# Linear attention with two feed-forward layers: the attention keys of jobs 4 to 19 transposed by VectorE, and the low parts of weight tiles 3 to 15 made by GpSimd

**Profiler page.** One profiled execution on the slowest core, in us unless ns is written; L12 is line 12 of the kernel. 1 busy time (PEld: TensorE's weight loads), 2 busy tenths in 40 slices (PEclk: granted clock), 3 DMA queues, 4 the chain that ended last, 5 costly groups with the idle time before them and its releaser, 6 DMA issues.

```text
span 882.5 us, 16260 instructions
## 1 busy us (share of the span) xinstructions
PE 873.4 (99%) x6282; PEld 724.2 (82%) x6282; DVE 596.8 (68%) x1054; ACT 594.8 (67%) x1026; POOL 61.4 (7%) x71
## 2 busy tenths in 40 slices
PE   8999999999999999999999999999999999999998
PEld 7788888888888888888888888888888888888886
DVE  6978545455444444342244799999898898898886
ACT  6776564554546555544566887887887887877874
POOL 0222111111111111110000000000000000000000
PEclk9999999999999999999999999999999999999999
DMA  9654221122112111100232201101001001000101
GB/s 260 205 154 129 65 81 45 44 81 73 60 45 80 45 45 60 44 13 1 92 107 90 89 19 37 37 0 37 36 1 37 36 1 37 36 0 1 37 1 36
DMA packets 25088, 50.60 MB, mean 57 GB/s; under 512 B 2674, under 2 KB 3442, under 8 KB 25010
## 3 DMA queue, kind: packets, MB, share of 16 engines
q1 hardware_dynamic: 25010, 49.56, 17.8%
HBM read 40.11 MB, written 9.44 MB: 56 GB/s over the span
## 4 chain that ended last, share of the span: by engine, by line
PE 98%; DMA 1%; SPq 0%; issue 0%; ACT 0%; DVE 0%; ACTq 0%
PE ps L1074 45%; PE ps L1091 44%; PE ps L1048 2%; PE ps L1018 2%; PE ps L1044 2%; PE ps L996 1%; PE ps L1064 1%; DMA work<-fkq 1%; SPq L287 0%; PE ps L993 0%; PE ps L1002 0%; SPq L300 0%; DVE work L749 0%; ACT work L500 0%; ACT work L541 0%
## 5 line engine op out<-in xcount | busy, mean ns | idle before, releaser
L1074 PE MATMUL ps<-xs,w_hi 128*128 128x512 f32 x1152 | 359.1, 393 | 0.0
L1074 PEld LDWEIGHTS ps<-xs,w_hi 128*128 128x128 f32 x1152 | 213.0, 188 | 43.6 <-issue 0.2
L1091 PE MATMUL ps<-g_hi,w_lo 128*128 128x512 f32 x576 | 224.1, 389 | 0.0
L1074 PE MATMUL ps<-xs,w_lo 128*128 128x512 f32 x576 | 224.1, 389 | 0.0
L1091 PE MATMUL ps<-g_hi,w_hi 128*128 128x512 f32 x576 | 224.1, 389 | 0.0
L1091 PE MATMUL ps<-g_lo,w_hi 128*128 128x512 f32 x576 | 224.1, 389 | 0.0
L834 DVE TENSOR_TENSOR g_lo<-gb,g_hi 128x512 fp32r<-128x512 f32 x96 | 68.0, 708 | 214.4 <-ACT gb L567 214.4
L562 ACT ACTIVATE rb<-ps 128x512 f32<-128x512 f32 x96 | 57.3, 597 | 159.7 <-PE ps L1074 159.7
L1074 PEld LDWEIGHTS ps<-xs,w_lo 128*128 128x128 f32 x576 | 108.1, 188 | 22.7
L1091 PEld LDWEIGHTS ps<-g_lo,w_hi 128*128 128x128 f32 x576 | 108.1, 188 | 22.5
L1091 PEld LDWEIGHTS ps<-g_hi,w_lo 128*128 128x128 f32 x576 | 108.1, 188 | 22.4
(11 more groups left out here) (82 smaller groups left out, 747.6 us busy)
## 6 DMA issues: line engine op xcount, KB each, us to landing
work<-fkq SPq DMA_DIRECT2D x68, 224.0 KB, 3.4
stage<-w SPq DMA_DIRECT2D x24, 384.0 KB, 3.1
work<-v_tok SPq DMA_DIRECT2D x22, 256.0 KB, 3.7
x_scratch<-yo SPq DMA_DIRECT2D x6, 768.0 KB, 3.8
xs<-x_scratch SPq DMA_DIRECT2D x6, 768.0 KB, 4.8
out<-work SPq DMA_DIRECT2D x17, 256.0 KB, 2.1
yo<-w SPq DMA_DIRECT2D x8, 384.0 KB, 5.0
work<-f_tok SPq DMA_DIRECT2D x4, 224.0 KB, 3.7
```

Of the source, the lines that this page charges most:

```text
L1074: ins = nc.tensor.matmul(bank, w[:, f, k * P:(k + 1) * P], xs[:, half, part, k, :], start=k == 0 and i == 0, stop=k == KT - 1 and i == 2)
L1091: ins = nc.tensor.matmul(ps[:, 5 + d, :], w[:, f, cols], g[:, slot, :], start=f == 0 and i == 0, stop=f == NF - 1 and i == 2)
```

**Old kernel.**

| | us |
|---|---|
| median of 3 runs | 884.91 |
| lowest and highest | 884.63, 886.27 |
| span of the profiled execution | 882.5 |
| PE busy | 873.4 (99%) |
| PE weight loads busy | 724.2 (82%) |
| VectorE (DVE) busy | 596.8 (68%) |
| ScalarE (ACT) busy | 594.8 (67%) |
| GpSimd (POOL) busy | 61.4 (7%) |

**Task.**

```python
def reference(q, k, v, f_logit, moe_w_in, moe_w_out, moe2_w_in, moe2_w_out):
    # q, k, v, f_logit: (4, 8, 768, 48)
    f = 1.0 / (1.0 + np.exp(-f_logit))
    state = zeros((4, 8, 48, 48))
    for t in range(768):
        state = f[:, :, t, :, None] * state + einsum('bhd,bhe->bhde', k[:, :, t], v[:, :, t])
        y[:, :, t] = einsum('bhd,bhde->bhe', q[:, :, t], state)
    x = y.transpose(0, 2, 1, 3).reshape(3072, 384)
    h = x @ moe_w_in                      # (384, 2048)
    x = maximum(h, 0) ** 2 @ moe_w_out    # (2048, 384)
    h = x @ moe2_w_in
    g = h * tanh(where(h > 20, h, log1p(exp(minimum(h, 20)))))
    return g @ moe2_w_out
```

**Modification.** From job 4 on TensorE does not transpose keys any more. For jobs 4 to 19 VectorE transposes them with its own transpose of 32 by 32 blocks, four heads' blocks in one instruction and sixteen instructions a job, from `kt` straight into `ktT` in SBUF; quarter 3 of the 112 rows is widened to 32 rows (the rows above 112 are set to zero once by GpSimd), is written to columns 0 to 31, and is written first, as it overlaps another quarter's place. ScalarE's copy of the turned keys is gone for these jobs. The keys of jobs 20 to 23 are not transposed by anybody. GpSimd now subtracts for the low parts of weight tiles 3 to 15 in its iterations 0 to 12, behind a job's products where one falls into the iteration. Waits are adapted.

```diff
--- before.py
+++ after.py
@@ -54,6 +54,7 @@
     ROWS = [(0, GAP), (GAP, R)]
     VALUES = [(0, D), (DV - D, DV)]
     SPLIT = NF * (NCH - 1)
+    TURNED = B
     assert N == 512 and NF == 16 and DM == 3 * P and NJ == 24 and H == 8 and D == Q + Q // 2
 
     x1_d = nc.dram_tensor("x1_scratch", (DM, TOK), F32, kind="Internal").ap()
@@ -189,10 +190,10 @@
         def ps_h2(t):
             return ps[:, t % 5, :]
 
-        names = """set_up zeroed st_zeroed const_ready causal_ready
+        names = """set_up zeroed st_zeroed kt_zeroed const_ready causal_ready
             ft_exped ft_capped ft_logged sums_done m_ready
             exped inv_f scanned logged p_ready ends_kept kt_ready gp_ready qp_ready qt_ready pc_ready
-            kT_done kT_out a_done a_out y_done kv_done s_added s_ready
+            kT_done kT_out kT_over kT_turned a_done a_out y_done kv_done s_added s_ready
             mx_kept mx_out mx_in mx_reduced flag_ready
             fsel_zeroed f_set_up f_loaded f_ready fv_loaded fkv_ready fst_ready fw_ready fy_done fy_out
             fy_stored fx_in fx_hi fx_split fh_done fr_ready fwt_ready fg_hi fg_ready fg_used fo_out f2_stored
@@ -248,6 +249,14 @@
 
         def key_rows(j):
             return ktT[:, j % 2, :, :]
+
+        def key_block(j, quarter):
+
+            at = (Q * quarter + Q // 2) % R
+            return ktT[:, j % 2, :, at:at + Q]
+
+        def turned(j):
+            return TURNED <= j < NJ - B
 
         def v_rows(j):
             return gb[:, j - 2, :].rearrange("p (h c) -> p h c", c=DV) if j in (2, 3) else vb[:, j % 2, :, :]
@@ -466,12 +475,15 @@
                                     pattern=[[0, 2], [1, HC]], channel_multiplier=-1).then_inc(s_["const_ready"], 1)
             nc.gpsimd.affine_select(out=ident[:], in_=ident[:], compare_op=ALU.not_equal, fill=1.0, base=0,
                                     pattern=[[1, P]], channel_multiplier=-1).then_inc(s_["const_ready"], 1)
+            pool.wait_ge(s_["const_ready"], 4)
+            nc.gpsimd.memset(kt[3 * Q:P, :, :, :], 0.0).then_inc(s_["kt_zeroed"], 1)
 
 
             def decayed_keys(j):
                 pool.wait_ge(k_in[j % 2], 16 * (j // 2 + 1))
                 pool.wait_ge(s_["scanned"], j - B + 1)
-                pool.wait_ge(s_["kT_done"], j - 1)
+                pool.wait_ge(s_["kT_done"], min(j - 1, TURNED))
+                wait(pool, s_["kT_turned"], min(j - 1, NJ - B) - TURNED)
                 pool.wait_ge(s_["a_done"], j - 1)
                 k = halves(kt[0:R, j % 2, :, :])
                 m, raw = halves(mb[0:R, j % 2, :, :]), halves(kb[0:R, j % 2, :, :])
@@ -483,9 +495,22 @@
                 nc.gpsimd.tensor_tensor(eb[0:R, j % 2, :, :], mb[0:R, j % 2, :, :], pb[0:R, j % 2, :, :],
                                         ALU.mult).then_inc(s_["gp_ready"], 1)
 
-            for j in range(B, NJ):
-                decayed_keys(j)
-                residual(j)
+            def weights_lo(u):
+                if u == 3:
+                    pool.wait_ge(s_["w_split"], u)
+                pool.wait_ge(s_["w_hi_ready"], u + 1)
+                nc.gpsimd.tensor_tensor(w_lo[:, u % NF, :], w_stage(u)[1], w_hi[:, u % NF, :].bitcast(F32),
+                                        ALU.subtract).then_inc(s_["w_split"], 1)
+
+            def iteration(k):
+                if (j := job(k, -3, 0)) is not None:
+                    decayed_keys(j)
+                    residual(j)
+                if k < NF - 3:
+                    weights_lo(w_tile(k))
+
+            for k in range(SPLIT):
+                iteration(k)
 
         @block.scalar
         def _(act):
@@ -613,7 +638,7 @@
             def iteration(k):
                 if k % NF == 2 and NF < k < NT and k != SPLIT + 2:
                     x2_out(k // NF - 1)
-                if (j := job(k, 0, 0)) is not None:
+                if (j := job(k, 0, 0)) is not None and j < TURNED:
                     keys_out(j)
                 if (j := job(k, 1, -1)) is not None:
                     x1_hi(j)
@@ -738,6 +763,7 @@
             def first_keys(j):
                 dve.wait_ge(k_in[j % 2], 16 * (j // 2 + 1))
                 dve.wait_ge(s_["m_ready"], j + 1)
+                dve.wait_ge(s_["kt_zeroed"], 1)
                 wait(dve, s_["kT_done"], j - 1)
                 wait(dve, s_["a_done"], j - 1)
                 nc.vector.scalar_tensor_tensor(out=kt[0:R, j % 2, :, :], in0=mb[0:R, j % 2, :, :], scalar=BOUND,
@@ -774,6 +800,19 @@
                     nc.vector.tensor_tensor(new[lo:hi, :, half, :], raw[lo:hi, :, half, :], ones, ALU.mult)
                 later = causal[:, 1:3, :].unsqueeze(1).to_broadcast([P, NP, 2, HC])
                 nc.vector.tensor_tensor(new[:, :, 1::2, :], raw[:, :, 1::2, :], later, ALU.mult).then_inc(s_["a_out"], 1)
+
+            def keys_turned(j):
+
+                dve.wait_ge(s_["kt_ready"], j + 1)
+                dve.wait_ge(s_["kv_done"], j - 1)
+                for quarter in (3, 0, 1, 2):
+                    for block in range(4):
+                        ins = nc.vector.transpose(key_block(j, quarter)[Q * block:Q * block + Q, :, :],
+                                                  kt[Q * quarter:Q * quarter + Q, j % 2, :, Q * block:Q * block + Q])
+                    if quarter == 3:
+                        ins.then_inc(s_["kT_over"], 1)
+                        dve.wait_ge(s_["kT_over"], j - TURNED + 1)
+                ins.then_inc(s_["kT_turned"], 1)
 
             def queries(j):
                 dve.wait_ge(s_["p_ready"], j + 1)
@@ -813,6 +852,8 @@
                 ins.then_inc(s_["s_ready"], 1)
 
             def weights_lo(u):
+                if u == NF:
+                    dve.wait_ge(s_["w_split"], u)
                 dve.wait_ge(s_["w_hi_ready"], u + 1)
                 nc.vector.tensor_tensor(w_lo[:, u % NF, :], w_stage(u)[1], w_hi[:, u % NF, :].bitcast(F32),
                                         ALU.subtract).then_inc(s_["w_split"], 1)
@@ -879,8 +920,10 @@
                 if (j := job(k, -1, 0)) is not None:
                     queries(j)
                     queries_refined(j)
-                if k < NT and (u := w_tile(k)) is not None:
+                if NF <= k < NT and (u := w_tile(k)) is not None:
                     weights_lo(u)
+                if (j := job(k, 1, 0)) is not None and turned(j):
+                    keys_turned(j)
                 if k == SPLIT - 6:
                     dve.wait_ge(s_["ends_kept"], NJ)
                     nc.vector.reduce_max(mx[0:R, 0:1], ends[0:R, :, :].rearrange("p j n -> p (j n)"), AX_X).then_inc(s_["mx_kept"], 1)
@@ -977,16 +1020,8 @@
         def _(pe):
             def keys(j):
                 pe.wait_ge(s_["kt_ready"], j + 1)
-                if j < B:
-                    pe.wait_ge(s_["p_ready"], j + 1)
-                    wait(pe, s_["kT_out"], j - 1)
-                else:
-                    pe.wait_ge(s_["xs_split"], j - 1 if j > B + 1 else 1)
-                if j == B:
-                    pe.wait_ge(s_["r1_ready"], 2)
-                if j == B + 1:
-                    pe.wait_ge(s_["kT_out"], B + 1)
-
+                pe.wait_ge(s_["p_ready"], j + 1)
+                wait(pe, s_["kT_out"], j - 1)
                 for n in (0, 2, 1, 3):
                     if j < B and n % 2 == 1:
                         for at in (0, HC):
@@ -1034,10 +1069,10 @@
                 pe.wait_ge(v_in[j if j < B else j % 2], 16 if j < B else 16 * (j // 2))
                 if j < 2:
                     pe.wait_ge(s_["p_ready"], j + 3)
+                elif B <= j < TURNED - 1:
+                    pe.wait_ge(s_["kT_out"], j + 2)
                 elif j >= B:
-                    pe.wait_ge(s_["kT_out"], min(j + 2, NJ))
-                if j == NJ - 1:
-                    pe.wait_ge(s_["xs_split"], j)
+                    pe.wait_ge(s_["xs_split"], j if j > B else 1)
                 if s > 0:
                     pe.wait_ge(s_["s_ready"], j - B + 1)
                     for d, i, n, at in FROM_STATE:
@@ -1056,12 +1091,14 @@
                     pe.wait_ge(s_["kT_out"], j + 1)
                     pe.wait_ge(s_["a_out"], 3 if j < 2 else 4)
                 else:
+                    wait(pe, s_["kT_turned"], j - TURNED + 1)
                     pe.wait_ge(s_["r1_ready"], begin[j + 1] + 1)
                 for n in range(NP):
                     for i in range(4):
                         lo, hi = Q * i, min(Q * i + Q, R)
+                        keys_t = key_block(j, i)[:, n, 0:hi - lo] if turned(j) else key_rows(j)[:, n, lo:hi]
                         v0, v1 = VALUES[i // 2]
-                        ins = nc.tensor.matmul(ps_kv(j)[lo:hi, n, :], key_rows(j)[:, n, lo:hi], v_rows(j)[:, 2 * n + i // 2, v0:v1],
+                        ins = nc.tensor.matmul(ps_kv(j)[lo:hi, n, :], keys_t, v_rows(j)[:, 2 * n + i // 2, v0:v1],
                                                start=True, stop=True, skip_group_check=True, tile_position=(0, lo))
```

(2 more changed lines are left out.)

**Predicted.** The prediction took TensorE to bound the kernel where the change acts: 884.9 - 8.2 (transposes gone) + 2.6 (tile 3 late) + 0.6 (tiles 6, 9, 14) = 879.7 us, range 877.0 to 882.5.

**After the run.** Change in run time: +0.55%.

The changed kernel took 889.81 us (median of 6 runs, 888.72 to 893.48) against 885.34 us (6 runs) before: a ratio of 1.0055, 95% interval 1.0039 to 1.0072. It became slower by 4.5 us (0.5%); 879.7 us had been forecast. The profiled execution is the slowest of the six (893.48 us, span 891.8 us).

A forecast was written before the change was run, and what follows sets the result against it.

The forecast's parts named there:

- TensorE gains 0.41 us for each job: Key transposes leave TensorE from job 4 on: 20 jobs at 0.41 us, 8.2 us off the path that sets the end.
- VectorE's transposes: VectorE gains sixteen 32 by 128 key transposes per job, about 0.2 us each, 3.3 us a job.
- The turned keys have several iterations. I expect no wait from this.: VectorE's added transposes fit its idle time, 2.0 us ahead of each of 63 low parts; no wait expected.
- GpSimd is late with tile 3: Behind job 4's residual, GpSimd has tile 3 ready at 38.5 us; TensorE wants it at 35.9: a 2.6 us stall.
- The further 0.2 us each at tiles 6, 9 and 14: These weight tiles also stand behind a residual on GpSimd and miss by about 0.2 us each, 0.6 together.
- what GpSimd does to VectorE: No term for GpSimd slowing VectorE; only GpSimd's slowing beside a busy VectorE was considered, as the way to end slower.
- The rival that I named: GpSimd needs 5.7 us a weight tile beside busy VectorE, 3.8 more at each of four tiles: 895 us; slower 0.04.

**Why the prediction was wrong.**

**Main cause.** The change put its new work into the first chunk, up to about 110 us, where the splitting of the weights, four closely spaced jobs and the first products already share the engines. What it gained elsewhere was real. With the transposes of jobs 4 to 7 and the weight tiles of GpSimd both taken out of this chunk, the kernel took 880.15 us, 4.7 us less than the kernel before as measured beside it; with the transposes added back there, 887.8 us, 2.8 more than before; with GpSimd's weight tiles added back instead, 886.15 us, 1.1 more; with both, 889.81 us, 4.5 more. So these two parts cost 7.4 and 5.8 us, 9.1 together, against a gain of 4.7 us; the intervals of these differences are some 1.5 us to either side. That the two overlap by some 4 us was not tested by itself. The traces suggest that part of it is a delay that covers another: in the whole change TensorE already ran 8 us late, and the queries of job 6, for which it waited 2.6 us with the transposes alone, were ready 0.45 us ahead of its scores.

**Right: TensorE gains 0.41 us for each job.** The forecast said 0.39 us of transposes and 0.02 us behind them for each of 20 jobs, 8.2 us in all. Behind the first chunk the trace shows this step: the tiles' distance from the kernel before falls by 0.41 us with each job, from 15.3 us at tile 15 to 10.4 us at tile 65. TensorE is busy 280.00 of 280.00 us from 110 to 390 us in both kernels.

**Wrong in size: VectorE's transposes.** The forecast scaled them from a 417 ns and a 717 ns operation to 0.2 us each and 3.3 us a job. They took 303 ns each, 5.07 us a job.

**Wrong, and the first failed step: "The turned keys have several iterations. I expect no wait from this."** The idle time behind it, 2.0 us a tile, was a mean over 30 to 340 us. It holds from 110 us on, where VectorE took up 71 us more for nothing. In the first chunk jobs stand two or three tiles apart and VectorE was already busy 81.3 of the first 110 us, and 16.5 of the 20 us from 70 to 90. With the transposes alone moved it was busy 96.6 of 110 us, TensorE waited 2.6 us and 2.5 us, and the kernel took 887.8 us. The first of these is not a wait for turned keys: the sixteen instructions stand ahead of the next job's queries on the same engine, which were finished at 74.76 us instead of 69.40, and the scores need them. The forecast asked when the transposes' result is wanted, and not what stands behind them in VectorE's order.

**Right: GpSimd is late with tile 3.** 1.9 us for a subtraction and a wait of 2.6 us were forecast; measured were 1.84 us, and waits of 2.4 us in the whole change and 2.1 us with the weight tiles moved alone. The further 0.2 us each at tiles 6, 9 and 14 did not show: with the weight tiles alone moved, the distance from the kernel before stays at 4.52 us from tile 4 to tile 10 and at 6.55 from tile 11 to tile 15.

**Wrong, the second failed step: what GpSimd does to VectorE.** The forecast let VectorE slow GpSimd down at worst, and put nothing for the other direction, which cost more. With the weight tiles alone on GpSimd the kernel took 891.49 us, 6.4 more than before, and its profile places 5.7 us ahead of tile 15. A low part of g of 0.69 us took 4.69 us, until GpSimd's third tile in a row had ended; in the whole change another took 4.65 us, and an operation of four elements a partition 4.83 us. With zeros written by GpSimd in place of the subtraction, which then reads nothing, the same low part took 0.69 us and the kernel 887.14 us, 2.3 more than before: some 4 us of the 6.4 are this hold-up, and some 2 us, the wait for tile 3, are lateness (the zeros took 1.5 us a tile against 1.84, so the split is approximate; they also came in 24 short pieces a tile, and no run tells the pieces from the missing reads). The Trainium skill, SBUF — State Buffer, section "Who interferes with whom", says that a VectorE instruction with two SBUF inputs contends with a GpSimd instruction that reads SBUF, and not with one that only writes it, since its second input comes through a port that GpSimd shares. The traces agree on all three kinds: with two inputs in SBUF 4.69 us instead of 0.69, with one of the two in PSUM 0.69 us inside a GpSimd subtraction, and beside a GpSimd that only writes 0.69 us. The sixteen transposes, with one input, took 5.07 us beside two of GpSimd's subtractions and a residual, and as much with GpSimd's weight tiles moved back.

**The rival that I named** priced GpSimd at 5.7 us a tile beside a busy VectorE and came to 895 us. Its mechanism did not happen: the thirteen tiles took 1.85 and 1.92 us on average by their two sources.

**The clock** was not in the forecast. In the profiled execution of the change it was 0.84 from 30 to 50 us and 0.83 from 90 to 110 us, behind waits of 2.4 and 3.5 us; nine products took 3.70 us behind the second instead of 2.26. With the weight tiles alone, a wait of 2.1 us left it at 1.00; with the transposes alone it was 0.60 from 74 to 78 us, behind the wait of 2.6 us, and 1.00 from 90 to 94 us, behind the one of 2.5 us. The six executions of the change had means between 0.990 and 0.998, so the slowest, which is the profiled one, shows more of this than the median has.

**Open:** the tiles start 0.5 to 4.1 us later than in the one trace of the kernel before, in every trace of the others. What sets the pace there, and whether the kernels differ in it, was not settled. With the whole change the profiled span was 9.3 us longer than before and the medians differ by 4.5 us; how much of that difference lies in these 4 us at the start is not known. The run with both parts out of the first chunk gained 4.7 us, where 16 jobs at 0.41 us are 6.6; in its fastest execution, whose span was 5.7 us below that of the one before, the later start of 0.7 us makes up the difference, in the median it is open.

**What to carry to other kernels.**

Read an engine's idle time in the stage where the new work lands, not over the whole stretch, and ask what stands behind the new instructions in that engine's order: 5 us of transposes were free with a job every 20 us, and cost waits with a job every 12 to 16 us and the weight splits beside it. Before work goes to GpSimd, count the VectorE operations beside it that read two tiles from SBUF; each may stand still until GpSimd's whole run of subtractions ends. Where a row names what ended a wait, compare the times: the releaser named for one wait here had ended 0.65 us before it. And when one change has two parts, run each without the other and without the crowded stage: here the version with neither part in the first chunk was faster than the kernel before, and no version with one of them there was.

**What the runs showed of the hardware that I had not expected.**

- A VectorE transpose of four 32 by 32 blocks (32x128, float32) took 303 ns, sixteen in a row 5.07 us.
- GpSimd's subtractions of 128x768 took 1.84 us each, back to back, and held up VectorE's operations with two SBUF inputs to the end of the run: 4.69 us for an operation of 0.69 and 4.83 us for one of 0.16; VectorE got no turn between these subtractions. With the weight tile ahead of the residual another operation of 0.69 us took 4.89 us, to the end of the residual; there VectorE did get a turn, and GpSimd's next subtraction took 2.24 us.
- GpSimd writing zeros (126 ns for 128x32, 48 of them in 2.94 us) did not hold up VectorE: its low part of g took 0.69 us beside them.
- Behind a wait of 3.5 us TensorE's nine products took 3.70 us instead of 2.26; behind waits of 2.1 and 2.5 us in other runs the granted clock stayed at 1.00, and behind waits of 2.4 and 2.6 us it was 0.60 over stretches of some 4 us.
